# Reordering GpSimd's opening work and placing three attention units one slot later in a fused attention and two-layer kernel

## The chip, the cores and the metric

The kernel runs on one core of a Trainium2 chip. The metric is the device time of one execution, in microseconds (us), lower is better; of several runs the median is quoted.

## What is computed

The inputs q, k, v have the shape 4 batches x 8 heads x 576 positions x 64. Two attentions are added: one over positions averaged by four (144 of them, its output repeated four times), and one over a band, where a query sees only keys less than four positions away. The sum, seen as 2304 tokens x 512, then goes through two layers in turn, each of them two products with a function between them (512 to 2048 and back to 512).

```python
s = scale * np.matmul(qq, kk.transpose(0, 1, 3, 2))   # both attentions, softmax over keys
out_up = np.repeat(sm_attn(q_d, k_d, v_d), 4, axis=2) # q_d, k_d, v_d: means of four positions
out_local = np.matmul(attn, v)                        # attn: softmax of scores masked to |i-j| < 4
x = out_up + out_local                                # then as 2304 x 512
h = x @ w_in;  g = h - np.tanh(h);  x = g @ w_out     # layer 1
h = x @ w2_in; g = h * np.cos(h);   out = g @ w2_out  # layer 2
```

## The kernel before

**The work.** Attention is cut into 28 units (`UNITS`): per batch five local ones of 116 queries and two pooled ones of four heads each. A unit is: scores (TensorE), row maximum (DVE), exponentials with their sums (ACT), guard, reciprocal and normalising (DVE), transposes (TensorE), their evacuation (`evacuate`, ACT, L728), the product with the values (`mixes`, TensorE) and the gathering of its result into `x` (`gather`, DVE, L945 to L974). The two layers go over six tiles of 384 tokens and 16 chunks of the hidden dimension, so 96 steps a layer. A step s is `hidden(s)`, 12 matmuls (L594), a function of it (ACT L750, DVE L992 for g), the split of g into a high part (`g_hi`, ACT L761) and a low part (`g_lo`, DVE L999), and `contract(s)`, 12 matmuls (L623). Each product is made of three, high x high, high x low and low x high, so x (`xh`, `xl`, DVE L980) and the weights (`wi_hi`, `wi_lo`, `wo_hi`, `wo_lo`) are split too.

**The stages.** Units 0 to 5 are worked off first, on their own. The others run between the matmuls of layer 1: step s of the loop has two places, 2s ahead of `hidden(s+2)` and 2s+1 ahead of `contract(s)`. `start_of(u)` gives the place of unit u's scores, every fifth place, with a shift by one from unit 19 and another from unit 25. A local unit's scores share a place with the mixing of the unit before; its transposes come one place ahead of its own mixing. Every engine's program is written out in the same order of steps and places.

**End of a tile.** After step 16t+15 the four accumulators of `contract` are copied to `stage` (`evacuate_out`): j = 0, 1 by ACT (L769) in the pass of that step, ahead of its odd place, j = 2, 3 by DVE (L1031) at the head of the next pass, ahead of its even place. The next `contract` may write accumulator j only when its copy is done. Then SP stores the tile.

**GpSimd (POOL) at the start.** It sums queries and keys by four for most blocks of batch 0 (`sums_of_block`, L1151 and L1153), issues a load that adds the fourth values into `vd` (L1202, it waits for the first load of `vd`), copies the last sums (L1210), adds two loaded sets of values (L1216), adds these to `vd` (L1221, `v_added`), and splits the four first chunks of `w_in` (L1225, L1229), then the rest of them (L1232). All of this is in the order of its program. TensorE's first pooled scores (L509) wait for the sums, its first pooled mixing (L557) for `v_added`. The step after needs the split weights (`lo_first`).

Of the kernel before, what the change touches and what calls it, by code (L numbers as in the profile page):

```python
# [13 lines left out]
P = 128  # L14
# [7 lines left out]
KC = DM // P  # L22
# [38 lines left out]
FIRST = 6  # L61
# [63 lines left out]
def after(count):  # L125
    return count + CREDIT


def build(nc, qkx, vx, qkf, v4, w_in, w_out, w2_in, w2_out, const, out):
    with ExitStack() as ctx:  # L130
        sem = lambda name: ctx.enter_context(nc.semaphore(name))
# [4 lines left out]
        def at(name, offset, shape, dt):  # L136
            return nc.alloc_sbuf_tensor_at(name, shape, dt, offset=origin + int(offset * KB))
# [9 lines left out]
        wi_raw = at("wi_raw", 0, [P, WG * KC, 512], F32)  # L147
# [25 lines left out]
        vd = at("vd", 196.5, [P, DM + P], F32)  # L173
        pair_sums = [at(f"pair_sums{i}", 101 + i, [P, 2 * PAIRS, 16, 2], F32) for i in range(2)]
        pair_sums_v = [at(f"pair_sums_v{i}", 170 + i, [P, 2 * PAIRS, 16, 2], F32) for i in range(2)]
        v_other, v_third = (at(f"v_other{i}", 96 + 2.5 * i, [P, DM + P], F32) for i in range(2))
# [13 lines left out]
        pair_summed, qk_summed, v_added = sem("pair_summed"), sem("qk_summed"), sem("v_added")  # L190
        qk_accumulated, v_accumulated = sem("qk_accumulated"), sem("v_accumulated")
        qk_ld = [sem(f"qk_ld{i}") for i in range(5)]
        v_ld = [sem(f"v_ld{i}") for i in range(5)]
        wi_ld = [[sem(f"wi_ld{m}_{n}") for n in range(WG)] for m in range(2)]
        wo_ld = [[sem(f"wo_ld{m}_{n}") for n in range(WG)] for m in range(2)]
        x2_ld = [sem(f"x2_ld{i}") for i in range(2)]
        y_stored, stored = sem("y_stored"), sem("stored")
# [101 lines left out]
        def wi_hi_of(n, kc):  # L299
            return wi_hi[:, n * KC + kc, :]  # L300

        def four_terms(u, hf, sums):

            n = UNITS[u][2]
            g0, gn, at_ = GROUPS[2 * n + hf]
            four = qk[LBUF[u]][:, :].rearrange("p (a h k) -> p a h k", a=2 * PAIRS, h=2)[:, :, hf, at_:at_ + FACTOR * gn]
            four = four.rearrange("p a (g e o) -> p a g e o", e=2, o=2)
            whole = qkd[:, 0:2 * PAIRS * SD].rearrange("p (a s) -> p a s", s=SD)
            return sums[hf][:, :, 0:gn, :], (four[:, :, :, :, 0], four[:, :, :, :, 1]), whole[:, :, g0:g0 + gn]
# [3 lines left out]

        def start_of(u):

            return 5 * (u - FIRST) - 2 + (u - FIRST >= 13) + (u - FIRST >= 19)

        def beside(u):

# [2 lines left out]
        def mix_at(u):  # L322
            return start_of(u + 1) if beside(u + 1) else start_of(u) + 4

        SCORES_AT = {start_of(u): u for u in range(FIRST + 1, NU)}
        TRANSPOSE_AT = {mix_at(u) - 1: u for u in range(FIRST, NU)}
        MIX_AT = {mix_at(u): u for u in range(FIRST, NU)}
# [6 lines left out]
        def _(sp):  # L334
# [23 lines left out]

            def load_wi(m, n, w):
                for c in range(KC):  # L360
                    sp.dma_start(wi_raw[:, n * KC + c, :], w[c * P:(c + 1) * P, n * 512:(n + 1) * 512]).then_inc(wi_ld[m][n], 16)

            def load_wo(m, n, w):
                sp.dma_start(wo_raw[n][:, :, :], w[n * 512:(n + 1) * 512, :].rearrange("(c p) n -> p c n", p=P)).then_inc(wo_ld[m][n], 16)
# [28 lines left out]
            load_v(2)  # L393
            load_v(3)
            load_wi(0, 0, w_in)
            load_wo(0, 0, w_out)
            load_v(FIRST)
            load_wi(0, 1, w_in)

            sp.wait_ge(qk_summed_v, after(2))  # L400
# [738 lines left out]
        def _(gp):  # L1139
# [3 lines left out]
            TT = nc.gpsimd.tensor_tensor  # L1143
            pieces = iter(range(1, 8 * WG * KC))

            def sums_of_block(u, before, halves=(0, 1)):

                gp.wait_ge(qk_ld[LBUF[u]], 16)
                for i, hf in enumerate(halves):
                    two, pairs_of, out_of = four_terms(u, hf, pair_sums)  # L1150
                    TT(two, *pairs_of, ALU.add).then_inc(pair_summed, 1)  # L1151
                    gp.wait_ge(pair_summed, after(before + i + 1))
                    TT(out_of, two[:, :, :, 0], two[:, :, :, 1], ALU.add).then_inc(qk_summed, 1)  # L1153
# [44 lines left out]

            sums_of_block(2, 2, (0,))

            gp.wait_ge(v_first, 16)
            gp.dma_start(vd[:, :], v4[0, 3], accum_op=ALU.add).then_inc(v_accumulated, 16)  # L1202

            sums_of_block(3, 3, (1, 0))
            sums_of_block(FIRST, 5, (1, 0))

            gp.wait_ge(qk_summed, after(7))
# [6 lines left out]
            for h in range(2):  # L1214
                cols = slice(320 * h, 320 * (h + 1))
                TT(v_other[:, cols], v_other[:, cols], v_third[:, cols], ALU.add).then_inc(pair_summed, 1)  # L1216
            gp.wait_ge(pair_summed, after(9))
            gp.wait_ge(v_accumulated, 16)
            for h in range(2):
                cols = slice(320 * h, 320 * (h + 1))  # L1220
                TT(vd[:, cols], vd[:, cols], v_other[:, cols], ALU.add).then_inc(v_added, 1)  # L1221

            gp.wait_ge(wi_ld[0][0], 16 * KC)
            for c in range(KC):
                nc.gpsimd.tensor_scalar(wi_hi_of(0, c), wi_raw[:, c, :], 1.0, 1.0, ALU.mult, ALU.mult).then_inc(hi_gp, 1)  # L1225
                gp.wait_ge(hi_gp, after(next(pieces)))
                for q in range(2):
                    cols = slice(q * P, (q + 1) * P)
                    TT(wi_lo[:, c, cols], wi_raw[:, c, cols], wi_hi_of(0, c)[:, cols].bitcast(F32), ALU.subtract).then_inc(lo_first, 1)  # L1229
# [75 lines left out]
```

## Time and profile before

| | |
|---|---|
| median of 3 runs | 890.59 us |
| lowest and highest | 889.15 and 890.75 us |
| the profiled execution's own time | 890.65 us |
| its span, first to last instruction | 888.4 us |
| TensorE matmuls busy | 876.5 us, 99% of the span |
| DVE, ACT, POOL busy | 524.6, 359.9, 144.5 us |
| mean granted TensorE clock | 0.998 of full speed |

The profiled execution's time is 2.25 us more than its span, for what lies outside the first and last instruction. An engine counts as busy while an instruction is in it; matmuls overlap, so the start of one to the start of the next is their pace, and the duration in a row is longer than that. "idle" in brackets is the time the engine stood still before the row, with what ended it.

### The profile page before, as it was taken

To read this page: it belongs to the slowest core of one execution; us is meant where nothing else is said; L and a number is where in the kernel's file an instruction comes from. 1 tells how busy PE (TensorE), PEld (TensorE's weight loads), DVE (VectorE), ACT (ScalarE), POOL (GpSimd) and SP (SyncE) were. 2 spreads that over 40 slices of the span, in tenths; PEclk is the share of its full clock that TensorE was granted. 3 is DMA by queue.
4 is the path that set the end of the run, shared out by engine and by line. 5 is a ranking of instruction groups with operands and counts; after the bars stand their busy time and mean duration, and the time that the engine had idled before them with its cause. 6 is when DMAs were issued, how large, how long until landed. Compare 5 with 4: busy or idle time off the path is not lost.

```text
span 888.4 us, 15449 instructions
## 1 busy us (share of the span) xinstructions
PE 876.5 (99%) x6105; PEld 819.8 (92%) x6105; DVE 524.6 (59%) x1074; ACT 359.9 (41%) x987; POOL 144.5 (16%) x167
## 2 busy tenths in 40 slices
PE   8999999999999999999999999999999999999998
PEld 6799999999998999999999999998999999999896
DVE  6754555445544532232254976876776776786775
ACT  6653445335433422222223543443443443443433
POOL 5879011001100000000499500000000000000000
PEclk9999999999999999999999999999999999999999
DMA  9971166016700200210342310010010100000000
GB/s 322 331 186 70 60 172 161 2 42 180 160 14 24 85 1 1 72 36 1 133 141 95 119 36 1 37 36 1 37 36 0 37 1 1 36 1 1 36 0 37
DMA packets 25464, 60.86 MB, mean 69 GB/s; under 512 B 2224, under 2 KB 5424, under 8 KB 25392
## 3 DMA queue, kind: packets, MB, share of 16 engines
q1 hardware_dynamic: 22656, 50.70, 16.5%
q0 software_dynamic: 2736, 9.18, 5.8%
q8 instruction: 48, 0.79, 0.4%
q14 instruction: 24, 0.20, 0.1%
HBM read 50.43 MB, written 9.44 MB: 67 GB/s over the span
## 4 chain that ended last, share of the span: by engine, by line
PE 96%; DVE 1%; DMA 1%; POOL 1%; ACT 0%; issue 0%; SPq 0%; DVEq 0%; POOLq 0%
PE ps L594 45%; PE ps L623 22%; PE ps L642 22%; PE ps L539 1%; PE ps L497 1%; PE ps L520 1%; DMA vd<-v_in 1%; PE ps L512 1%; PE ps L524 1%; PE ps L557 0%; PE ps L561 0%; PE ps L552 0%; DVE ps L864 0%; POOL pair_sums L1151 0%; ACT ps L715 0%
## 5 line engine op out<-in xcount | busy, mean ns | idle before, releaser
L594 PE MATMUL ps<-xh,wi_hi 128*128 128x384 f32 x768 | 261.2, 340 | 0.7 <-issue 0.4
L594 PE MATMUL ps<-xh,wi_lo 128*128 128x384 f32 x768 | 258.6, 337 | 0.0
L594 PE MATMUL ps<-xl,wi_hi 128*128 128x384 f32 x768 | 258.1, 336 | 0.0
L594 PEld LDWEIGHTS ps<-xh,wi_hi 128*128 128x128 f32 x768 | 144.7, 188 | 6.7 <-DVE xl L980 0.5
L594 PEld LDWEIGHTS ps<-xl,wi_hi 128*128 128x128 f32 x768 | 144.8, 188 | 4.0
L594 PEld LDWEIGHTS ps<-xh,wi_lo 128*128 128x128 f32 x768 | 144.7, 188 | 0.0
L761 ACT ACTIVATE gh<-rem 128x384 fp32r<-128x384 f32 x96 | 50.5, 526 | 213.3 <-PE ps L642 142.1
L992 DVE TENSOR_TENSOR ps<-ps,fn 128x384 f32<-128x384 f32 x96 | 54.3, 565 | 138.7 <-ACT fn L750 138.6
L623 PE MATMUL ps<-gh,wo_hi 128*128 128x384 f32 x384 | 130.8, 341 | 1.9 <-DVE stage L1031 1.9
L623 PE MATMUL ps<-gl,wo_hi 128*128 128x384 f32 x384 | 128.5, 335 | 0.0
L623 PE MATMUL ps<-gh,wo_lo 128*128 128x384 f32 x384 | 128.4, 334 | 0.0
L642 PE MATMUL ps<-wo_hi,gl 128*128 128x512 f32 x288 | 113.9, 396 | 0.0
L642 PE MATMUL ps<-wo_lo,gh 128*128 128x512 f32 x288 | 113.7, 395 | 0.0
L642 PE MATMUL ps<-wo_hi,gh 128*128 128x512 f32 x288 | 111.9, 389 | 0.0
L750 ACT ACTIVATE fn<-ps 128x384 f32<-128x384 f32 x96 | 49.7, 517 | 136.4 <-PE ps L594 136.4
L1007 DVE TENSOR_SCALAR fn<-ps 128x384 f32<-128x384 f32 x96 | 53.4, 556 | 65.9 <-PE ps L594 65.9
L715 ACT ACTIVATE ps<-ps,stats 128x64 f32<-128x64 f32 (+1 forms) x196 | 55.2, 351 | 81.0 <-DVE stats L870 81.0
L999 DVE TENSOR_TENSOR gl<-ps,gh 128x384 fp32r<-128x384 f32 x96 | 53.5, 558 | 41.8 <-ACT gh L761 41.6
L623 PEld LDWEIGHTS ps<-gh,wo_hi 128*128 128x128 f32 x384 | 72.1, 188 | 3.4 <-DVE stage L1031 2.2
L623 PEld LDWEIGHTS ps<-gl,wo_hi 128*128 128x128 f32 x384 | 72.1, 188 | 0.1
L623 PEld LDWEIGHTS ps<-gh,wo_lo 128*128 128x128 f32 x384 | 72.1, 188 | 0.0
L761 ACT ACTIVATE gh<-ps 128x384 fp32r<-128x384 f32 x96 | 48.6, 506 | 56.4 <-DVE ps L992 55.9
(119 smaller groups left out, 1062.6 us busy)
## 6 DMA issues: line engine op xcount, KB each, us to landing
qk<-qkx_in SPq DMA_DIRECT2D x20, 512.0 KB, 5.2
wi_raw<-w_in_in SPq DMA_DIRECT2D x32, 256.0 KB, 4.6
wo_raw<-w_out_in SPq DMA_DIRECT2D x8, 1024.0 KB, 9.0
qkd<-qkf_in POOLq DMA_DIRECT2D x9, 640.0 KB, 7.3
vb<-vx_in SPq DMA_DIRECT2D x20, 256.0 KB, 3.8
y_between<-stage SPq DMA_DIRECT2D x6, 768.0 KB, 4.9
x<-y_between SPq DMA_DIRECT2D x6, 768.0 KB, 4.8
out<-stage SPq DMA_DIRECT2D x18, 256.0 KB, 2.2
```

The lines of the kernel that those rows point to most:

```text
L497: mm = MM(ps[rows, bank + hf, c0 + pair * KW:c0 + (pair + 1) * KW], qb[i][window, cols], kb[i][window, cols], start=True, stop=True)
L512: mm = MM(slot_of(u, head_slot(u, h4)), qd[rows, pair, 0:QF], kd[rows, pair, :], start=True, stop=True)
L520: mm = nc.tensor.transpose(ps[:, bank + pair // 2, (pair % 2) * P:(pair % 2 + 1) * P], p_u[:, pair * P:(pair + 1) * P], eye_f)
L594: mm = MM(ps[:, h_bank(s), 0:NT], w, xx[:, kc, :], start=(n == 0), stop=(n == last))
L623: mm = MM(ps[:, j, 0:NT], w[:, c % 4, cols], gg[:, :], start=(first and n == 0), stop=(last and n == 2))
L642: mm = MM(ps[:, out_bank(t, j), :], gg[:, cols], w[:, c % 4, :], start=(first and n == 0), stop=(last and n == 2))
L715: e = nc.scalar.activation(slot_of(u, c), slot_of(u, c), ACT.Exp, scale=scale, bias=negmax[:, u % 2, c:c + 1], accum_out=sums_of(u)[:, c:c ...
L750: nc.scalar.activation(fn[s % 2][:, :], ps[:, h_bank(s), 0:NT], ACT.Tanh).then_inc(f_done, 1)
L761: nc.scalar.activation(gh[s % 3][:, :], place_of_g(s), ACT.Copy).then_inc(gh_done, 1)
L992: nc.vector.tensor_tensor(place_of_g(s), h, fn[s % 2][:, :], ALU.subtract).then_inc(g_done, 1)
L999: nc.vector.tensor_tensor(gl[s % 3][:, :], place_of_g(s), gh[s % 3][:, :].bitcast(F32), ALU.subtract).then_inc(gl_done, 1)
L1007: nc.vector.tensor_scalar(fn[s % 2][:, :], ps[:, h_bank(s), 0:NT], 1.0 / TWO_PI, MAGIC, ALU.mult, ALU.add).then_inc(u_done, 1)
```

## The change

Three parts. (1) `sums_of_block(3, ...)` moves ahead of the accumulating load of `vd` on POOL. (2) The first four chunks of `w_in` get a semaphore each (`wi_first`), and POOL splits chunks 0 and 1 ahead of the sum into `vd`, chunks 2 and 3 behind it. (3) In `start_of` the second shift, for units 25 to 27, is two rather than one: their places go from 95, 100, 105 to 96, 101, 106.

```diff
--- before.py
+++ after.py
@@ -192,6 +192,7 @@
         qk_ld = [sem(f"qk_ld{i}") for i in range(5)]
         v_ld = [sem(f"v_ld{i}") for i in range(5)]
         wi_ld = [[sem(f"wi_ld{m}_{n}") for n in range(WG)] for m in range(2)]
+        wi_first = [sem(f"wi_first{c}") for c in range(KC)]
         wo_ld = [[sem(f"wo_ld{m}_{n}") for n in range(WG)] for m in range(2)]
         x2_ld = [sem(f"x2_ld{i}") for i in range(2)]
         y_stored, stored = sem("y_stored"), sem("stored")
@@ -313,7 +314,7 @@
 
         def start_of(u):
 
-            return 5 * (u - FIRST) - 2 + (u - FIRST >= 13) + (u - FIRST >= 19)
+            return 5 * (u - FIRST) - 2 + (u - FIRST >= 13) + 2 * (u - FIRST >= 19)
 
         def beside(u):
 
@@ -358,7 +359,8 @@
 
             def load_wi(m, n, w):
                 for c in range(KC):
-                    sp.dma_start(wi_raw[:, n * KC + c, :], w[c * P:(c + 1) * P, n * 512:(n + 1) * 512]).then_inc(wi_ld[m][n], 16)
+                    sp.dma_start(wi_raw[:, n * KC + c, :], w[c * P:(c + 1) * P, n * 512:(n + 1) * 512]).then_inc(
+                        wi_first[c] if (m, n) == (0, 0) else wi_ld[m][n], 16)
 
             def load_wo(m, n, w):
                 sp.dma_start(wo_raw[n][:, :, :], w[n * 512:(n + 1) * 512, :].rearrange("(c p) n -> p c n", p=P)).then_inc(wo_ld[m][n], 16)
@@ -1198,10 +1200,10 @@
 
             sums_of_block(2, 2, (0,))
 
+            sums_of_block(3, 3, (1, 0))
+
             gp.wait_ge(v_first, 16)
             gp.dma_start(vd[:, :], v4[0, 3], accum_op=ALU.add).then_inc(v_accumulated, 16)
-
-            sums_of_block(3, 3, (1, 0))
             sums_of_block(FIRST, 5, (1, 0))
 
             gp.wait_ge(qk_summed, after(7))
@@ -1214,14 +1216,16 @@
             for h in range(2):
                 cols = slice(320 * h, 320 * (h + 1))
                 TT(v_other[:, cols], v_other[:, cols], v_third[:, cols], ALU.add).then_inc(pair_summed, 1)
-            gp.wait_ge(pair_summed, after(9))
-            gp.wait_ge(v_accumulated, 16)
-            for h in range(2):
-                cols = slice(320 * h, 320 * (h + 1))
-                TT(vd[:, cols], vd[:, cols], v_other[:, cols], ALU.add).then_inc(v_added, 1)
-
-            gp.wait_ge(wi_ld[0][0], 16 * KC)
+
             for c in range(KC):
+                if c == 2:
+
+                    gp.wait_ge(pair_summed, after(9))
+                    gp.wait_ge(v_accumulated, 16)
+                    for h in range(2):
+                        cols = slice(320 * h, 320 * (h + 1))
+                        TT(vd[:, cols], vd[:, cols], v_other[:, cols], ALU.add).then_inc(v_added, 1)
+                gp.wait_ge(wi_first[c], 16)
                 nc.gpsimd.tensor_scalar(wi_hi_of(0, c), wi_raw[:, c, :], 1.0, 1.0, ALU.mult, ALU.mult).then_inc(hi_gp, 1)
                 gp.wait_ge(hi_gp, after(next(pieces)))
                 for q in range(2):
```

In the rows below the changed kernel's line numbers are two (some four to six, on POOL) higher than before for the same instruction.

On POOL, around the accumulating load: before,

```order
L1153 TENSOR_TENSOR qkd<-pair_sums_94 128x8x15
L1202 DMA vd<-v_in 128x640
L1151 TENSOR_TENSOR pair_sums_95<-qk_84 128x8x28
L1153 TENSOR_TENSOR qkd<-pair_sums_95 128x8x14
L1151 TENSOR_TENSOR pair_sums_94<-qk_84 128x8x30
L1153 TENSOR_TENSOR qkd<-pair_sums_94 128x8x15
```

and now (`qk_84` is block 3):

```order
L1155 TENSOR_TENSOR qkd<-pair_sums_94 128x8x15
L1153 TENSOR_TENSOR pair_sums_95<-qk_84 128x8x28
L1155 TENSOR_TENSOR qkd<-pair_sums_95 128x8x14
L1153 TENSOR_TENSOR pair_sums_94<-qk_84 128x8x30
L1155 TENSOR_TENSOR qkd<-pair_sums_94 128x8x15
L1206 DMA vd<-v_in 128x640
```

The load is issued four instructions later; what follows it is as before. Further on, on POOL around the sum into `vd`: before,

```order
L1216 TENSOR_TENSOR v_other_98<-v_other_98,v_other_99 128x320 x2
L1221 TENSOR_TENSOR vd<-vd,v_other_98 128x320 x2
L1225 TENSOR_SCALAR wi_hi<-wi_raw 128x512
L1229 TENSOR_TENSOR wi_lo<-wi_raw,wi_hi 128x128 x2
L1225 TENSOR_SCALAR wi_hi<-wi_raw 128x512
```

and now:

```order
L1218 TENSOR_TENSOR v_other_98<-v_other_98,v_other_99 128x320 x2
L1229 TENSOR_SCALAR wi_hi<-wi_raw 128x512
L1233 TENSOR_TENSOR wi_lo<-wi_raw,wi_hi 128x128 x2
L1229 TENSOR_SCALAR wi_hi<-wi_raw 128x512
L1233 TENSOR_TENSOR wi_lo<-wi_raw,wi_hi 128x128 x2
L1227 TENSOR_TENSOR vd<-vd,v_other_98 128x320 x2
```

Six instructions, the splits of two chunks, now stand between the two sums. On DVE, at the end of tile 2, where unit 25's scores (L862 to L883) and the gathering of unit 24 (L972, L974) stand: before,

```order
L972 TENSOR_TENSOR x<-x,ps 128x2x232
L974 COPY x<-ps 128x2x280
L862 TENSOR_TENSOR ps<-ps,mask_r 128x2x256
L864 TENSOR_REDUCE ps<-ps 128x8
L870 TENSOR_SCALAR stats<-ps 128x8
L877 TENSOR_SCALAR stats<-ps 128x8
L883 RECIPROCAL stats<-stats 128x8
L999 TENSOR_TENSOR gl_75<-ps,gh_72 128x384
L900 TENSOR_TENSOR pr_all<-ps,stats 128x2x4x64
L1031 COPY stage<-ps 128x384 x2
```

and now:

```order
L1001 TENSOR_TENSOR gl_75<-ps,gh_72 128x384
L1033 COPY stage<-ps 128x384 x2
L974 TENSOR_TENSOR x<-x,ps 128x2x232
L976 COPY x<-ps 128x2x280
L864 TENSOR_TENSOR ps<-ps,mask_r 128x2x256
L866 TENSOR_REDUCE ps<-ps 128x8
L872 TENSOR_SCALAR stats<-ps 128x8
L879 TENSOR_SCALAR stats<-ps 128x8
L885 RECIPROCAL stats<-stats 128x8
L994 TENSOR_TENSOR ps<-ps,fn_77 128x384
```

The two copies to `stage` now stand ahead of the unit's work instead of behind it, and the next g (L994, L992 before) behind it. ACT's evacuation of unit 24 (L728, 128x640) goes at the same place from ahead of its own two copies to `stage` to right behind them, and TensorE's transposes and mixing of units 24 to 27 and scores of 25 to 27 each go one place on. SP's store of tile 2 goes ahead of the loads of unit 26.

## Rows read from the trace of the kernel before

**Rows 1.** The page, part 4: the chain that ended last, shares by engine.

```profile
PE 96%; DVE 1%; DMA 1%; POOL 1%; ACT 0%; issue 0%; SPq 0%; DVEq 0%; POOLq 0%
```

**Rows 2.** Waits from 60 to 889 us, TensorE: total us, times, longest.

```profile
PE ps L623 <- DVE stage L1031: 1.9, 1, 1.9
```

**Rows 3.** Stretches: length, busy us (instructions) by engine, granted clock, DMA share, GB/s.

```profile
core 0: us, PE busy (x) PEld busy (x) DVE busy (x) ACT busy (x) POOL busy (x), PEclk, DMA share, GB/s
20.00:24.00 4.00, 2.52 (x51) 1.95 (x47) 3.82 (x13) 2.74 (x15) 3.83 (x8) 1.00 1.05 400
284.60:286.00 1.40, 1.40 (x7) 1.40 (x6) 0.56 (x1) 0.29 (x1) 0.00 (x0) 0.53 0.00 0
```

**Rows 4.** Timeline, TensorE, 280 to 289 us: start, us, then the instruction, [idle before].

```profile
280.36 0.33 PE L623 MATMUL ps<-gh,wo_hi 128*128 128x384 f32 x1
...
283.48 0.44 PE L623 MATMUL ps<-gh,wo_hi 128*128 128x384 f32 x1 [1.91 <-DVE stage L1031]
...
284.63 0.46 PE L594 MATMUL ps<-xh,wi_hi 128*128 128x384 f32 x1
...
288.28 0.60 PE L520 MATMUL ps<-eye_r,pr_all 128*128 128x128 f32 x4
```

**Rows 5.** Timeline, DVE and ACT, 272 to 284 us.

```profile
272.51 0.71 ACT L728 ACTIVATE pr_all<-ps 128x640 f32<-128x640 f32 x1 [1.01 <-PE ps L524]
...
276.84 0.73 DVE L974 COPY x<-ps 128x560 f32<-128x560 f32 x1
...
282.88 1.01 DVE L1031 COPY stage<-ps 128x384 f32<-128x384 f32 x2
```

**Rows 6.** Timeline around place 64, the end of tile 1, 194 to 207 us.

```profile
196.06 0.59 ACT L728 ACTIVATE pr_all<-ps 128x512 f32<-128x512 f32 x1
...
196.70 0.69 PE L539 MATMUL ps<-pr_all,vb 64*64 64x58 f32 x32
...
204.45 0.56 DVE L999 TENSOR_TENSOR gl<-ps,gh 128x384 fp32r<-128x384 f32 x1
...
206.60 0.42 PE L594 MATMUL ps<-xh,wi_hi 128*128 128x384 f32 x1
```

**Rows 7.** The chain in order of time, 180 to 220 us: start, us, engine line.

```profile
202.24 2.08 PE ps L594 x12
```

**Rows 8.** Timeline, POOL, 10 to 23 us.

```profile
10.68 1.02 POOL L1202 DMA_DIRECT2D vd<-v_in  x1 [1.16 <-DMA vd<-v_in]
...
13.74 0.54 POOL L1151 TENSOR_TENSOR pair_sums<-qk 128x208 f32<-128x208 f32 x1
...
15.83 0.56 POOL L1210 TENSOR_SCALAR qkd<-qkd 64x64 f32<-64x64 f32 x2
...
19.58 1.69 POOL L1221 TENSOR_TENSOR vd<-vd,v_other 128x320 f32<-128x320 f32 x2 [1.43 <-DMA vd<-v_in]
21.23 0.62 POOL L1225 TENSOR_SCALAR wi_hi<-wi_raw 128x512 fp32r<-128x512 f32 x1
...
22.77 0.62 POOL L1225 TENSOR_SCALAR wi_hi<-wi_raw 128x512 fp32r<-128x512 f32 x1
```

**Rows 9.** Timeline, TensorE, 15 to 26 us.

```profile
16.64 0.45 PE L509 MATMUL ps<-qkd 128*32 128x144 f32 x8 [0.45 <-POOL qkd L1210]
...
25.19 0.66 PE L557 MATMUL ps<-pt,vd 128*64 128x128 f32 x8
```

**Rows 10.** Issues at 3.1 (qk, block 3), 7.6 (wi_raw, chunk 1), 10.7: us to landing.

```profile
qk<-qkx_in SPq DMA_DIRECT2D x1, 512.0 KB, 6.5
...
wi_raw<-w_in_in SPq DMA_DIRECT2D x1, 256.0 KB, 11.6
...
vd<-v_in POOLq DMA_DIRECT2D x1, 320.0 KB, 8.8
```

**Rows 11.** Instructions of vd, 0 to 60 us: issue to landing.

```profile
DMA to landing us min/median/max: 5.0/7.8/11.0
```

**Rows 12.** Line L980, all 48; then timeline, 28 to 30 us, DVE and TensorE.

```profile
L980 DVE TENSOR_TENSOR xl<-x,xh x48: 546/550/1505, 27.8 to 795.4; 128x384 fp32r<-128x384 f32 x48
...
28.45 1.08 DVE L980 TENSOR_TENSOR xl<-x,xh 128x384 fp32r<-128x384 f32 x1
...
29.58 0.44 PE L594 MATMUL ps<-xh,wi_hi 128*128 128x384 f32 x1 [0.20 <-DVE xl L980]
```

## Prediction, made before the changed kernel was run

> **What bounds the kernel now.** I read the chain of waits first: TensorE is 96% of it [rows 1]. A change on GpSimd (POOL), ACT or DVE is therefore worth what it takes out of TensorE's standstills, and nothing else. Next, TensorE's own waits behind the opening: from 60 us to the end there is just one of over a microsecond, 1.9 us for DVE's copy to `stage` [rows 2]. Then the granted clock over the stretches around it: 1.00 nearly everywhere, but 0.53 in the 1.4 us after that wait [rows 3], which is the 1.2 GHz level instead of 2.4. Last, the opening by its timelines: TensorE waits 0.45 us for POOL's sums [rows 9], and POOL itself stands still twice, 1.16 us until the first load of `vd` is there and 1.43 us until its accumulating load is [rows 8]. Against that the changed order is read, part by part. I count from the profiled execution, 890.65 us (span 888.4 and 2.25 around it), 0.06 above the median of the three runs, so no correction between them is needed.
>
> **Units 25 to 27 one place on.** This is the large term. Undisturbed, 12 matmuls of 384 columns take 2.08 us [rows 7]. The `contract` that opens tile 3 starts at 280.36, so the next `hidden` was due at 282.44; it starts at 284.63 [rows 4]. The standstill costs 2.19 us. Its cause is DVE's order: at place 95 DVE has unit 24's gathering and all of unit 25's row work ahead of its two copies, which therefore start only at 282.88 [rows 5], while accumulator 2 is wanted at 281.40. Then comes the second part: that `hidden` runs from 284.63 to 288.28, 3.65 us instead of 2.08, with the clock at half in it [rows 3, 4]. The fall costs 1.57 us. Together 3.76 us. In the changed order the copies stand right behind the last `contract` of tile 2, with the unit's mixing, its scores and a whole `hidden` (2.08 us) to cover 1.01 us of copying [rows 5, 7]. Both parts go.
>
> What is late next? The kernel has the same pattern one tile earlier: unit 19's scores stand at place 64, behind the copies of tile 1, and TensorE waits for nothing there of any size [rows 2]. Two things differ at place 96, because the unit that is mixed there, 24, is a pooled one.
> - ACT now evacuates the transposed rows behind its own copies to `stage`. At place 64 this evacuation ends at 196.65 and TensorE's mixing starts at 196.70 [rows 6]: no slack. For unit 24 it has 640 columns, 0.71 us against 0.59 [rows 5, 6]. So TensorE waits 0.12 us. Bounds: 0 to 0.2.
> - DVE's gathering has a second piece, 0.73 us [rows 5], ahead of the next g. At place 64 the low part of that g is ready at 204.45 + 0.56 = 205.01, and the `hidden` that waits for it starts at 206.60 [rows 6]: 1.59 us to spare, 0.86 when 0.73 is taken off. Nothing, while those 0.86 us last.
>
> Units 26 and 27 at places 101 and 106 fall as units 20 and 21 do at 69 and 74 relative to their tile's start, where no wait shows. SP's store of tile 2 goes ahead of unit 26's loads, whose own wait, for unit 25's scores, comes later than the copies. Nothing. Term: -3.76 + 0.12 = **-3.64 us**.
>
> **Block 3's sums ahead of the accumulating load.** Block 3 lands 6.5 us after 3.1, at 9.6 [rows 10], when POOL goes idle (10.68 - 1.16 = 9.52), so the 1.16 us fill with work. A block takes 13.74 to 15.83, 2.09 us [rows 8]. All sums are ready about 1.0 us earlier, and TensorE, which waited 0.45 us for them, is ready at 16.19: it gains **0.45 us** [rows 9], the rest is lost to its own previous work. Everything of units 3 to 5 up to 29.58 hangs on those scores through short waits between TensorE, DVE and ACT, so I let 0.45 pass whole; if some other cover catches it, the least is 0.
>
> The price: the load is issued at 9.6 + 2.1 = 11.7 rather than 10.68 and lands, with the same 8.8 us [rows 10], at 20.5 instead of 19.5.
>
> **Two splits ahead of the values' sum.** POOL, done with the sums at 15.4 (16.39 before), adds the two loaded sets, the same shape as the 1.69 of the later sum, and comes free at 17.1. Chunk 1 of `w_in` was issued at 7.6 and lands 11.6 later, at 19.2 [rows 10]; a split takes 22.77 - 21.23 = 1.54 us [rows 8]. So both splits are done at 20.8, just behind the landing of `vd`, and the sum, 1.69 us, ends at 22.5, against 21.2 before. Who waits for it is the mixing at 25.19 [rows 9], now 24.74: 2.2 us of cover are left of 4. Cost nothing. All four splits end at 22.5 + 3.1 = 25.6 instead of 27.4; neither of the first two nor of the last two was waited for. What TensorE does wait for at 29.58 is DVE's second `xl` [rows 12].
>
> That one is the unknown. It took 1.08 us where the median of 48 is 0.55 [rows 12], while POOL was splitting beside it. POOL's four last pieces now run from about 25.6 to 28.6, the `xl` from 28.0, so POOL is still in its last piece. Bounds: the whole excess of 0.53 goes, or none of it. I take **0.10 us**, near none, since the overlap stays. The Trainium skill (SBUF — State Buffer, "SBUF: two separate sides") says that GpSimd and a DVE instruction with two SBUF inputs lock each other out for a whole instruction. By that rule the `xl` either waits a piece out or doesn't, and the start would give 0.98 or 0.45 us rather than 0.55; the trace agrees as far as 1.08 against 0.55 goes.
>
> **Sum.** 890.65 - 3.64 - 0.45 - 0.10 = 886.46, rounded **886.5 us**. That is 0.46% less; about 0.2%, 1.8 us, is what a measurement of this kernel can tell from no change.
>
> **Rivals.**
> - *The clock falls once anyway.* The denser opening, or some short wait, could cost the half-speed stretch that tile 3 no longer pays. For it: the three runs of before lie at 889.15 and 890.6 to 890.75, and the gap of 1.5 us is just about the 1.57 of one slow stretch, so a fall seems to depend on the run. Against: with TensorE busy 2.52 us of 4 in the opening the clock stayed at 1.00 [rows 3]. Time: 886.46 + 1.57 = 888.0. The Trainium skill (TensorE: Matmul & The Clock Gate, "What's actually happening") says that the activity monitor runs free of the program, so that one and the same idle time can be punished or not; that speaks for this rival, and no run here separates it yet.
> - *The stall only moves.* DVE has 0.86 us to spare at the `hidden` behind unit 24's gathering. If its row work comes 3 us late there, TensorE stands some 2.2 us and the clock falls again: 886.46 + 3.76 = 890.2, no change. Against: every duration on that path is from place 64's own rows.
> - *The values' sum comes too late (slower than before).* The mixing at 24.74 waits for it. The load must land by 24.74 - 1.69 = 23.05. If it lands d later, TensorE stands for d and the clock falls, another 1.57. Against a gain of 4.19 it decides from d = 2.6: the load landing at 25.7, 14 us after its issue, the sum ready at 27.4 instead of 22.5. The slowest load of `vd` took 11.0 [rows 11], which would be in time still, barely. With d = 3.5 the time would be 890.65 - 4.19 + 3.5 + 1.57 = 891.5.
> - *The opening gives nothing* (sums ready earlier, TensorE no earlier): 887.0, inside the forecast's own range.
>
> **How the numbers follow.** Forecast 0.82, with 885.7 to 887.4 of its own (the `xl`'s excess gone, the ACT wait at 0, and the opening's gain at 0). Clock falls anyway 0.09, stall moves 0.05, values too late 0.02; 0.02 for what I don't see, half of it slower. The range reaches to the first rival and leaves the others out: 885.6 to 888.2. Faster by over 0.2% (under 888.8): 0.82 + 0.09, rounded to 0.91. Within 0.2%: 0.06. Slower: 0.03.
>
> **What would show it.** Right: no wait of TensorE's for `stage` and no stretch of halved clock near 280 us; a wait of about 0.1 us at L541 or L559, the mixing of unit 24, for ACT; L511 starting at 16.2 without a wait; `vd`'s sum ending near 22.5; POOL idle briefly for chunk 0 or 1 rather than for `vd` alone. Wrong: a PEclk under 1.00 anywhere behind 30 us; a wait of over 0.3 us at the mixing of unit 24 or the `hidden` two steps on; L559's first use near 24.7 waiting for POOL; or `hidden(0)` no earlier than 29.5 although L511 is.

## The result, and the profile after

| | before | after |
|---|---|---|
| median | 890.59 us | 886.87 us |
| lowest and highest, 7 runs each | 889.15 to 890.83 | 886.41 to 887.39 |
| the profiled execution | 890.65 us, span 888.4 | 886.87 us, span 884.6 |
| mean granted TensorE clock in it | 0.998 | 1.000 |

After against before the ratio is 0.9967 (95%: 0.9957 to 0.9977), some 2.9 us less: faster by more than the 0.2% that can be told from no change. The medians differ by 3.7 us; before's runs come in two groups, near 889.2 (three of these seven) and near 890.7 (four), and its median fell into the upper one. The forecast of 886.5 is 0.4 us off, inside its range.

The page of the changed kernel: busy time by engine (part 1), then the chain that ended last (part 4).

```profile
PE 875.3 (99%) x6105; PEld 818.8 (93%) x6105; DVE 523.9 (59%) x1074; ACT 359.6 (41%) x987; POOL 144.3 (16%) x167
...
PE 98%; DVE 1%; ACT 0%; issue 0%; POOL 0%; POOLq 0%; ACTq 0%
```

TensorE's share of the chain rose from 96 to 98% [rows 1], and the span fell by 3.8 us. Where it came out is read at the two places of the change. At the end of tile 2 the waits view for TensorE, 40 to 889 us, has no entry left (it leaves out the shortest waits), where before it had 1.9 us for DVE's copy [rows 2]. Stretches of the changed kernel around that place (columns as in [rows 3]):

```profile
276.00:280.00 4.00, 3.87 (x62) 3.14 (x61) 3.10 (x6) 0.87 (x2) 0.00 (x0) 1.00 0.18 75
280.00:283.00 3.00, 3.00 (x19) 3.00 (x19) 1.08 (x3) 1.81 (x15) 0.00 (x0) 1.00 1.00 322
283.00:286.00 3.00, 3.00 (x19) 3.00 (x18) 2.52 (x6) 1.68 (x7) 0.00 (x0) 1.00 0.04 15
```

TensorE is busy throughout and the clock is 1.00, where it was 0.53 [rows 3]. The chain in order of time there (start, us, what):

```profile
274.31 0.55 PE ps L625 x3
...
274.94 0.48 ACT stage L771
...
275.79 0.71 ACT pr_all L730
...
276.54 0.66 PE ps L559 x8
...
278.20 2.30 PE ps L596 x12
280.50 2.08 PE ps L625 x12
282.58 2.08 PE ps L596 x12
```

The last `contract` of tile 2 starts at 274.31 and would end 2.08 later, at 276.39; the mixing of unit 24 starts at 276.54. So 0.15 us are left of it, for ACT, whose evacuation now stands behind its own copy to `stage`. The `contract` that opens tile 3 and the `hidden` behind it take 2.08 each. DVE's row there, from its timeline:

```profile
277.38 1.01 DVE L1033 COPY stage<-ps 128x384 f32<-128x384 f32 x2
278.32 0.64 DVE L974 TENSOR_TENSOR x<-x,ps 128x464 f32<-128x464 f32 x1
278.88 0.73 DVE L976 COPY x<-ps 128x560 f32<-128x560 f32 x1
```

The copies end at 278.4, 2.1 us ahead of the `contract` at 280.50; before, they began at 282.88 [rows 5], with that `contract` under way since 280.36 [rows 4].

In the opening, POOL's timeline of the changed kernel, 9 to 29 us:

```profile
9.51 0.57 POOL L1153 TENSOR_TENSOR pair_sums<-qk 128x224 f32<-128x224 f32 x1
...
11.50 1.01 POOL L1206 DMA_DIRECT2D vd<-v_in  x1
...
14.64 0.56 POOL L1212 TENSOR_SCALAR qkd<-qkd 64x64 f32<-64x64 f32 x2
...
17.67 0.62 POOL L1229 TENSOR_SCALAR wi_hi<-wi_raw 128x512 fp32r<-128x512 f32 x1 [0.72 <-DMA wi_raw<-w_in_in]
...
20.73 1.68 POOL L1227 TENSOR_TENSOR vd<-vd,v_other 128x320 f32<-128x320 f32 x2
...
25.44 3.53 POOL L1236 TENSOR_TENSOR wi_lo<-wi_raw,wi_hi 128x256 fp32r<-128x256 f32 x4
```

Block 3's sums fill the 1.16 us in which POOL waited for `vd`, the sums are complete at 15.2 instead of 16.4, and the values' sum ends at 22.4. TensorE's timeline, 5 to 30 us:

```profile
5.05 0.77 PE L487 MATMUL ps<-mask_r,eye_r 128*128 128x256 f32 x2
5.75 1.53 PE L493 MATMUL ps<-qk 64*64 64x64 f32 x32
...
16.02 0.69 PE L541 MATMUL ps<-pt,vb 64*64 64x58 f32 x32 [0.70 <-ACT pt L730]
16.64 0.45 PE L511 MATMUL ps<-qkd 128*32 128x144 f32 x8
...
25.18 0.66 PE L559 MATMUL ps<-pt,vd 128*64 128x128 f32 x8
...
29.45 0.44 PE L596 MATMUL ps<-xh,wi_hi 128*128 128x384 f32 x1 [0.20 <-DVE xl L982]
```

The pooled scores (L511) no longer wait for POOL, and yet start at 16.64 as before [rows 9]. TensorE itself is late. The same two rows of before, and the mixing ahead of its pooled scores:

```profile
5.18 0.47 PE L485 MATMUL ps<-mask_r,eye_r 128*128 128x256 f32 x2 [0.17 <-DMA qk<-qkx_in]
5.59 1.15 PE L491 MATMUL ps<-qk 64*64 64x64 f32 x32
...
15.50 0.69 PE L539 MATMUL ps<-pt,vb 64*64 64x58 f32 x32 [0.71 <-ACT pt L728]
```

The first scores took 1.53 us instead of 1.15 and the two transposed masks 0.77 instead of 0.47, the same instructions on the same data: in this execution TensorE came up to its full pace later, and L541 follows 0.52 us late. That this goes with the execution and not with the changed order is seen further down, where one program shows both paces. So in the one pair of profiled executions the opening gave 29.58 - 29.45 = 0.13 us, and the end of tile 2 gave 2.19 + 1.57 - 0.15 = 3.61. Together 3.74 of the 3.8 us.

### The profile page after: what moved, and what is told of

Same layout as the page of the kernel before. It is cut to its first block, busy times and chain, and to the rows that moved or that the text cites. A ratio compares the mean times of both kernels' runs of the same rounds, so it can differ in the third digit from the quotient of the medians.

```text
span 884.6 us, 15449 instructions
## 1 busy us (share of the span) xinstructions
PE 875.3 (99%) x6105; PEld 818.8 (93%) x6105; DVE 523.9 (59%) x1074; ACT 359.6 (41%) x987; POOL 144.3 (16%) x167
## 3 DMA queue, kind: packets, MB, share of 16 engines
q1 hardware_dynamic: 22656, 50.70, 16.4%
## 4 chain that ended last, share of the span: by engine, by line
PE 98%; DVE 1%; ACT 0%; issue 0%; POOL 0%; POOLq 0%; ACTq 0%
PE ps L596 46%; PE ps L625 23%; PE ps L644 23%; PE ps L541 1%; PE ps L522 1%; PE ps L499 1%; PE ps L471 1%; PE ps L526 1%; PE ps L493 1%; PE ps L514 0%; PE ps L559 0%; PE ps L563 0%; PE ps L554 0%; DVE ps L866 0%; DVE x L949 0%
## 5 line engine op out<-in xcount | busy, mean ns | idle before, releaser
L994 DVE TENSOR_TENSOR ps<-ps,fn 128x384 f32<-128x384 f32 x96 | 54.3, 565 | 134.0 <-ACT fn L752 133.9
```

The costliest lines, as they stand in the source:

```text
L994: nc.vector.tensor_tensor(place_of_g(s), h, fn[s % 2][:, :], ALU.subtract).then_inc(g_done, 1)
```

## The experiments

Each kernel was timed together with before on the same chip, which gave 84 more runs of before. 43 lie below 889.8 (median 889.18), 41 above (median 890.88), and the median of all is 889.72. "Lower" and "upper" below mean such groups. The mean granted clock parts them only in the main: it is 0.998 or less in 34 of the 41 upper runs and in none of the lower ones, but 0.999 or 1.000 in the other seven upper runs.

**Before, unchanged.** No edit: is the fall of the clock part of the price of every run?

> The kernel before, unchanged, to see how its runs differ. Runs so far lie in two groups, about 889.15 and 890.6 to 890.8 us. Theory (the wait at the end of tile 2 is followed by a fall of TensorE's clock only in some runs): the runs near 890.7 have a mean granted clock of about 0.998, since 3.65 us at half speed are 0.2% of the span, and those near 889.15 one of 0.999 to 1.000, and the groups are 1.5 us apart. Rival (the groups come from when the clock rises in the opening, worth some 0.5 us): the clock doesn't follow the groups, or they are 0.5 apart.

Measured: 890.39 us, ratio 1.0005 (0.9996 to 1.0013). Five runs at 888.9 to 889.8 with a mean clock of 1.000, six at 890.4 to 891.1 with 0.998. The profiled execution was of the upper group; its one wait of TensorE's behind 60 us, and stretches behind it:

```profile
PE ps L623 <- DVE stage L1031: 1.9, 1, 1.9
...
283.30:284.00 0.70, 0.70 (x4) 0.70 (x5) 0.70 (x2) 0.00 (x0) 0.00 (x0) 1.00 0.00 0
...
284.50:285.00 0.50, 0.50 (x4) 0.50 (x3) 0.36 (x1) 0.11 (x1) 0.00 (x0) 0.54 0.00 0
285.00:287.00 2.00, 2.00 (x8) 2.00 (x7) 0.20 (x1) 0.00 (x0) 0.00 (x0) 0.50 0.00 0
```

The stall is there, and half the clock (the 1.2 GHz level) behind it: 8 matmuls in 2 us. 3.4 us at half are 0.002 of a mean clock, which is what parts the groups here, and their distance, 1.6 to 1.7 us, is about the 1.57 that I had priced the fall at. But not every run pays it: with these eleven, 40 of 95 runs of before have a mean clock of 0.998 or less.

**The three units alone.**

```diff
-            return 5 * (u - FIRST) - 2 + (u - FIRST >= 13) + (u - FIRST >= 19)
+            return 5 * (u - FIRST) - 2 + (u - FIRST >= 13) + 2 * (u - FIRST >= 19)
```

> Only the third part of the change: units 25 to 27 one place on. Theory (nearly all of the gain is the wait for DVE's copies and the clock's fall behind it): 886.9 to 887.4 us, no wait for the copies to stage near 280 us, clock 1.00 there, a wait of 0.15 us at the mixing of unit 24. TensorE's first pooled scores may wait up to 0.45 us for POOL. Rival (the opening's reordering carries a good part): 888 us or more.

Measured: 888.52, ratio 0.9983 (0.9975 to 0.9992). Five runs lie at 886.9 to 887.4 (median 887.08), seven at 888.4 to 889.1. The lower group stands 2.1 us under before's lower group, which is about the stall of 2.19 less the 0.15 for ACT. Its profile (887.41) has no wait of TensorE's behind 40 us and POOL's wait in the opening:

```profile
PE ps L509 <- POOL qkd L1210: 0.4, 1, 0.4
```

The upper group I had not expected: there is no stall at tile 3 to fall behind. Its mean clock is 1.000 in five of the seven and 0.997 in two. Two more single runs of the same kernel, meant to catch an upper execution in a profile, gave 887.29 and 887.61:

> The third part alone once more, for a trace of a run of its upper group (888.4 to 889.1 us; the trace of the first time fell in the lower one, at 887.4). Theory (the upper group is a fall of TensorE's clock, or a late first rise of it, in the opening, where TensorE stands still for POOL and DVE by turns): in a run of that group the matmuls ahead of 36 us run at half pace for some microseconds longer, and everything behind 40 us is as in the other trace. Rival (something behind place 95): the stages ahead of 270 us take the same time as in the first trace, and the 1.6 us are lost later. In a run of the lower group this look tells nothing.

> As e8_shift_look, a second try for a trace of the upper group: a longer opening by some 1.6 us with matmuls at half pace (theory), or a loss behind 270 us (rival).

Neither was of the upper group, so they decide nothing about it. They do show something else. TensorE's first scores in the first run of this kernel (887.41), then in the last (887.61):

```profile
5.81 1.15 PE L491 MATMUL ps<-qk 64*64 64x64 f32 x32
...
5.71 1.85 PE L491 MATMUL ps<-qk 64*64 64x64 f32 x32
```

The program is the same; only the execution differs, and TensorE's L539 follows at 15.72 and at 16.31.

**The opening alone** (parts 1 and 2, places as before; the edit is against the changed kernel).

```diff
-            return 5 * (u - FIRST) - 2 + (u - FIRST >= 13) + 2 * (u - FIRST >= 19)
+            return 5 * (u - FIRST) - 2 + (u - FIRST >= 13) + (u - FIRST >= 19)
```

> Only the first two parts: POOL's reordering of the opening, places as before. Theory (the opening's gain is 0 to 0.45 us, the whole of it only where TensorE arrives at the first pooled scores early): 890.1 to 890.6 us in runs with the clock's fall, 888.7 to 889.1 without; the wait for the copies to stage (about 1.9 us) is there again, and that of the first pooled scores for POOL is gone. Rival (the opening counts whole, with more behind it): 0.6 us or more below the kernel before, run by run.

Measured: 888.90, ratio 0.9989 (0.9980 to 0.9997). Ten runs at 888.2 to 889.4, one at 890.5, and a mean clock of 0.999 or 1.000 in all eleven, that one too. Wait and stretch of its profile (888.90), as above:

```profile
PE ps L625 <- DVE stage L1033: 1.9, 1, 1.9
...
285.00:287.00 2.00, 2.00 (x15) 1.97 (x14) 0.27 (x1) 0.26 (x1) 0.00 (x0) 1.00 0.00 0
```

The same stall of 1.9 us, and the clock stays at 1.00. So the stall's length alone does not decide whether the clock falls. By the mean clock none of these eleven runs paid for a fall, against 18 of the 46 runs of before taken with them. Against before's lower group the opening gives 0.3 us.

**The stall filled.** Before, with 11 matmuls that are overwritten by the next ones put into the first `contract` of tile 3, ahead of accumulator 1's own, so that TensorE works where it stood.

```diff
+                        if s == 3 * FC and j == 1:
+                            for _ in range(11):
+                                MM(ps[:, j, 0:NT], hi[:, c % 4, cols], g_hi[:, :], start=True, stop=True)
                         for n, (w, gg) in enumerate(((hi, g_hi), (lo, g_hi), (hi, g_lo))):
```

> The kernel before with 11 further matmuls of 384 columns in the contraction that opens tile 3, ahead of accumulator 1's own (which starts anew, so the result is unchanged). They take 11 x 0.173 = 1.9 us, the length of the wait for the copies. Theory (the clock falls because TensorE stands still there): no wait of over 0.3 us, the clock stays at 1.00 behind it, and the time is 890.7 - 1.57 = 889.1 us in every run, as the wait's own 2.1 us are only filled. Rival (the slow stretch has another cause): clock about 0.5 near 285 us again and 890.7 us.

Measured: 889.18, ratio 0.9997 (0.9988 to 1.0005); nine runs at 888.9 to 889.4, two at 890.8, with a mean clock of 0.999 or 1.000 in all eleven. TensorE's timeline of it:

```profile
280.98 2.07 PE L622 MATMUL ps<-gh,wo_hi 128*128 128x384 f32 x11
...
284.75 0.33 PE L594 MATMUL ps<-xh,wi_hi 128*128 128x384 f32 x1
...
286.83 0.38 PE L520 MATMUL ps<-eye_r,pr_all 128*128 128x128 f32 x2
```

The time of the stall is spent all the same (the `hidden` starts at 284.75; it was 284.63), but that `hidden` takes 2.08 us instead of 3.65. Hence two prices that can be paid apart: 2.2 for the wait, 1.57 for the fall behind it. That it was the filling that kept the clock up is not shown: the opening alone kept it in eleven runs with the stall left open, and before's own lower group lies at the same 889.2.

**The places as before, the copies in DVE's idle time.** Is it DVE's order that made the stall, or the place? Opening as in the changed kernel, units 25 to 27 at 95, 100, 105; at place 95 DVE does the two copies between the row maximum and the guard, where it waits for ACT anyway. Against the changed kernel, beside the line of `start_of` shown last:

```diff
                     maximum(now)
+                    if place == 95:
+                        evacuate_out(2)
                     guard(now)
...
-                if s > 0 and s % FC == 0:
+                if s > 0 and s % FC == 0 and s != 48:
                     evacuate_out(s // FC - 1)
```

> The changed kernel with units 25 to 27 back at places 95, 100 and 105, but DVE's two copies to stage of tile 2 placed in its own idle time there, between unit 25's row maximum and its guard, where it waits 2.28 us for ACT. Theory (what stalls TensorE is only that the copies stand behind unit 25's row work): no wait for stage near 280 us, no fall of the clock, no wait of 0.15 us at the mixing of unit 24; 886.9 us, within 0.3 of the changed kernel. Rival (place 95 costs in another way too, or the guard, now behind the copies, makes the low part of g late): a wait of over 0.5 us at a matmul between 276 and 290 us, 887.5 us or more.

Measured: 886.86, ratio 0.9958 (0.9945 to 0.9972), beside the changed kernel's 886.87 and 887.07. DVE's timeline (profile of 886.45):

```profile
278.52 1.02 DVE L1033 COPY stage<-ps 128x384 f32<-128x384 f32 x2
280.88 0.17 DVE L879 TENSOR_SCALAR stats<-ps 128x8 f32<-128x8 f32 x1 [1.35 <-ACT ps L717]
```

The copies end at 279.5, TensorE waits for nothing there (the mixing of unit 24 follows its `contract` at once too), and DVE stands idle for 1.35 us more. The order on DVE was the whole cause of the stall; moving three units is one way to mend it, these four lines another.

**The changed kernel again, and with either half of the opening.** First unchanged:

> The changed kernel, unchanged, for more runs of it. Of the kernel with the third part alone, 7 of 12 runs lay near 888.4 to 889.1 and 5 near 886.9 to 887.4 us; of the whole change all 7 so far lay at 886.4 to 887.4. Theory (the opening's reordering is what keeps a loss of some 1.6 us out of about half the runs): 886.4 to 887.4 in nearly all runs again. Rival (that second group is of the chip or of chance, and the first 7 runs were lucky): several runs near 888.5 to 889.

Then part 3 with part 1 alone (before's program with the load behind block 3's sums), and part 3 with part 2 alone. The edit of the first, against before and beside the line of `start_of`; the second is the changed kernel with these lines the other way round:

```diff
+            sums_of_block(3, 3, (1, 0))
             gp.wait_ge(v_first, 16)
             gp.dma_start(vd[:, :], v4[0, 3], accum_op=ALU.add).then_inc(v_accumulated, 16)
-            sums_of_block(3, 3, (1, 0))
```

> The third part and the first: places shifted, block 3's sums ahead of the accumulating load, but all splits behind the values' sum. TensorE's wait for POOL's sums at its first pooled scores is gone. Theory A (that wait is what sets off the second loss): 886.4 to 887.4 in nearly all runs. Theory B (the order of the splits does it): two groups, 886.9 to 887.4 and 888.4 to 889.1, as with the third part alone.

> The third part and the second: places shifted, two splits ahead of the values' sum, but block 3's sums behind the accumulating load. TensorE's wait of up to 0.45 us for POOL's sums stays. Theory A (that wait sets off the second loss): two groups again, with about half of the runs at 888.4 to 889.1. Theory B (the order of the splits does it): 886.9 to 887.4 in nearly all runs.

| of the opening | median, us | ratio to before | runs over 888.0 |
|---|---|---|---|
| both parts | 887.07 | 0.9965 (0.9952 to 0.9978) | 2 of 12 |
| block 3's sums only | 886.74 | 0.9961 (0.9948 to 0.9975) | 0 of 10 |
| splits only | 887.62 | 0.9971 (0.9959 to 0.9982) | 4 of 12 |

The splits ahead of the values' sum (part 2) give nothing: without them the kernel is as fast. What works is part 1. And where it is left out, TensorE's wait of up to 0.5 us for POOL can come back, and runs over 888.0 are frequent: counted over all kernels without the stall, 11 of 26 without part 1 (units alone with its two single runs, and splits only), and 2 of 41 with it (the changed kernel twice, block 3 only, the copies in idle time, and the last kernel below). With the stall it is 47 of 95 runs of before over 889.8, and 1 of 11 with the opening alone.

The limit of 888.0 was set after the runs were seen, and kernels timed together differ less clearly: 4 of 12 against 2 of 22 in the table. The wait by itself doesn't make an upper run either. Three profiled executions of the lower group have it, of the units alone (887.41 and 887.29) and of the splits only (887.23); TensorE's row of the last:

```profile
16.56 0.45 PE L511 MATMUL ps<-qkd 128*32 128x144 f32 x8 [0.46 <-POOL qkd L1212]
```

**The sum last.** The rival that ends slower: the changed kernel with the values' sum behind all the splits.

```diff
             for c in range(KC):
-                if c == 2:
-
-                    gp.wait_ge(pair_summed, after(9))
-                    gp.wait_ge(v_accumulated, 16)
-                    for h in range(2):
...
                 TT(wi_lo[:, c, 256:], wi_raw[:, c, 256:], wi_hi_of(0, c)[:, 256:].bitcast(F32), ALU.subtract).then_inc(wi_split, 1)
+            gp.wait_ge(pair_summed, after(9))
+            gp.wait_ge(v_accumulated, 16)
+            for h in range(2):
...
```

> The changed kernel with the values' sum behind all the splits of the first chunks and of their rest, to measure what a late sum costs. POOL's sum then starts at about 28.7 - 1.7 = 27.0 and ends near 28.7 us, where TensorE wants it at 25.2 (24.7 in early runs), so the mixing of units 4 and 5 stands about 3.5 to 4 us. Theory (TensorE waits one for one, as the prediction's slower rival priced it, d + 1.57 with the clock's fall): 887.0 + 3.6 = 890.6 without a fall, 892.2 with one. Rival (the opening has other slack that takes part of it): under 889.5 us.

Measured: 893.43, ratio 1.0030 (1.0018 to 1.0041), all ten runs at 892.3 to 894.3, their clocks 0.992 to 0.996. TensorE's mixing in the timeline (profile of 892.26), then stretches:

```profile
28.63 1.12 PE L559 MATMUL ps<-pt,vd 128*64 128x128 f32 x8 [2.52 <-POOL vd L1235]
...
24.50:25.00 0.50, 0.26 (x2) 0.22 (x2) 0.50 (x2) 0.43 (x1) 0.48 (x1) 0.61 1.05 389
...
26.20:28.60 2.40, 0.00 (x0) 0.00 (x0) 0.00 (x0) 1.68 (x3) 2.29 (x3) 0.50 1.05 409
...
30.00:34.00 4.00, 4.00 (x57) 2.91 (x49) 2.96 (x5) 1.46 (x3) 0.00 (x0) 0.50 1.05 385
...
34.50:35.00 0.50, 0.50 (x4) 0.50 (x3) 0.19 (x1) 0.50 (x2) 0.00 (x0) 0.65 0.63 234
```

The mixing comes 3.45 us later than the changed kernel's 25.18, and the clock is at half for 10 us, from about 24.7 to 34.8; at tile 3 before it was there for 3.4, from 284.6 to 288.0. The first matmul of `hidden(0)` in the changed kernel's profile, then here:

```profile
28.48 0.41 PE L596 MATMUL ps<-xh,wi_hi 128*128 128x384 f32 x1 [0.23 <-issue]
...
33.90 0.69 PE L596 MATMUL ps<-xh,wi_hi 128*128 128x384 f32 x1
```

It starts 5.42 us later, and that is all that parts the two profiled executions (892.26 and 886.87, 5.39). So 1.97 come on top of the delay of the mixing, between it and `hidden(0)`, with TensorE at half clock. The medians, 893.43 and 887.07, are 6.4 apart; no trace of a run in the middle of this kernel's ten says where its further microsecond goes. So a values' sum that late does make the kernel slower than before, as the rival said, and the fall cost more than the 1.57 that I had taken from tile 3: 1.97 in the execution that can be read. But the order of things is not the rival's: the clock is already down at 24.7, and the standstill of 2.5 us begins at 26.1. The wait can have kept it down; it cannot have brought it down in this execution. Nor had TensorE done less before: from 14 to 24.5 us it was busy 7.63 us, against 7.40 in the changed kernel's profile and 6.93 in before's, both with the clock at 1.00. What brought it down, in a kernel that differs until then in POOL's order only, is open.

In this profile DVE's pair of `xl` runs with POOL idle, since 28.5:

```profile
32.00 1.03 DVE L982 TENSOR_TENSOR xl<-x,xh 128x384 fp32r<-128x384 f32 x2 [0.59 <-ACT xh L746]
```

Without a split beside it the pair takes 1.03 us, each `xl` some 0.55.

**The changed kernel with both remaining waits taken on.** ACT evacuates unit 24 ahead of its copies, and POOL's last piece of the first splits waits until the second `xl` is done.

```diff
                 tanh_of_h(s + AHEAD)
+                attention(2 * s + 1)
                 if s > 0 and s % FC == FC - 1:

                     evacuate_out(s // FC)
-                attention(2 * s + 1)
...
             for c in range(KC):
+                if c == 3:
+                    gp.wait_ge(xl_done, after(2))
                 gp.wait_ge(wi_split, after(c))
```

> The changed kernel with two more moves: ACT evacuates a unit's transposed rows ahead of its copies to stage at the end of a tile, and POOL's last piece of the first splits waits for DVE's second xl. Theory (both waits are what they look like): the wait of 0.15 us at the mixing of unit 24 is gone, the second xl takes 0.55 to 0.7 us instead of 1.10 and TensorE's matmuls behind it start 0.4 to 0.5 us earlier; 886.87 - 0.15 - 0.45 = 886.3 us. Rival (POOL's earlier piece already holds the xl up, or the late piece then hits the third or fourth xl): no more than 0.15 us better.

Measured: 886.14, ratio 0.9953 (0.9936 to 0.9970), seven runs at 886.0 to 886.8; beside the changed kernel's 887.07, timed together with it, it is 0.9 us less, and the fastest kernel of this study. The chain at the end of tile 2, and the pair of `xl` in DVE's timeline:

```profile
273.78 2.10 PE ps L625 x12
275.87 0.59 PE ps L559 x8
...
27.33 1.57 DVE L982 TENSOR_TENSOR xl<-x,xh 128x384 fp32r<-128x384 f32 x2 [0.59 <-ACT xh L746]
```

The mixing follows the `contract` at once, so the 0.15 us are gone. `hidden(0)` starts its second part, the one that waits for the second `xl`, at 28.95, against 29.45 in the changed kernel's profile:

```profile
28.95 0.44 PE L596 MATMUL ps<-xh,wi_hi 128*128 128x384 f32 x1 [0.20 <-DVE xl L982]
```

The pair of `xl` takes the same 1.57 us as in the changed kernel: POOL was in its earlier pieces by then (it started them at 26.64, not 25.44), and holding the last one back freed nothing. That half of the theory was not put to the test. In this execution TensorE was early (L541 at 15.54, 16.02 in the changed kernel's profile) and L511 started at 16.16 without a wait. So of the 0.84 us between the two profiled executions (886.03 and 886.87) 0.50 is there at `hidden(0)`, by an early start of TensorE that no edit made, and 0.15 is ACT's wait. Whether all seven runs started early is not shown. Their medians also differ in what lies outside the first and last instruction: 1.83 to 1.91 us in all seven, 2.17 to 2.31 in every run of the other kernels, which holds 0.4 of the 0.9. Of the 0.9 us only the 0.15 can be put down to an edit.

## Why the prediction was right, and where it was off

**The end of tile 2** was right in each of its steps. The stall of 2.19 us went, and the filled stall shows it as a price of its own; the fall of 1.57 went, and the two groups of before's runs stand 1.6 to 1.7 apart; DVE's order was the cause of the stall. The ACT wait came, 0.15 against 0.12. DVE's 0.86 us of slack held: no `hidden` waited. What I mis-sized is not the term but its frequency: I set the sum against one profiled execution, near the median of three runs, two of them in the upper group. Over 84 runs before's median is 889.72, 0.9 us lower, and half of them are in the lower group. So the change is worth 2.1 us of stall in every run, and about 0.8 on average for the upper group, not 3.76. With the opening's 0.3 that makes 3.2; the means of the runs differ by 3.1 (890.14 over 84 of before, 887.0 over 19 of the changed kernel).

The forecast time of 886.5 does not hang on that, since the fall was in the execution counted from and was taken off again. The size of the gain does, and there chance helped: 4.1 us were forecast, and the medians happened to differ by 3.7 because four of before's seven runs lay in the upper group. The 0.4 us that the time is off lies in the opening: 0.55 was forecast there, 0.13 came out in the profiled execution. The narrow range, 885.7 to 887.4, is wider than its own terms give (885.9 with ACT's wait and the `xl`'s excess gone, 887.1 without the opening's gain and with the longest ACT wait).

**Block 3's sums** did on POOL what I wrote (load issued at 11.5, sums at 15.2, the wait for POOL gone), and the start at 16.2 without a wait is in the trace of the last kernel. But 0.45 us was the size only for an execution in which TensorE comes early. In the profiled one of the changed kernel it was late by 0.52, and the step gave 0.13 at `hidden(0)`; between the lower groups of runs it gives 0.3. That it would also go with fewer runs in the upper group I did not see.

**Two splits ahead of the values' sum** cost nothing: the sum ended at 22.4, forecast 22.5, and the mixing at 25.18 did not wait. The first two splits were done at 20.7, forecast 20.8. They bring nothing either. **The second `xl`** kept all of its excess, 1.09 us against 1.08 before and a median of 0.56 in this stretch, with POOL's pieces (25.44 to 29.0) still beside it; my 0.10 should have been 0. The Trainium skill (SBUF — State Buffer, "SBUF: two separate sides") has GpSimd and a two-input DVE instruction exclude each other; the trace agrees in kind: the pair takes 1.57 us beside POOL's splits in the changed kernel's profile, and 1.03 with POOL idle in the profile with the sum last. So my bound of 0.53 for the excess was right, and what I left open was only whether POOL would be done in time; it was not.

**The rivals.** "The clock falls once anyway" did not occur in the profiled run of the changed kernel (mean clock 1.000); 2 of its 19 runs lie near where it would put them, 888.09 and 888.20, but both with a mean clock of 1.000, so by the clock they are not that rival either. "The stall only moves" did not. "The values' sum comes too late" needs far more than the change does, and then costs more than I had said. The Trainium skill (TensorE: Matmul & The Clock Gate, "What's actually happening") has the activity monitor run free of the program. The trace agrees as far as it goes, without showing the reason: the same 1.9 us stall was followed by half the clock in both profiles of before and by the full clock in that of the opening alone, and by the mean clock only 40 of before's 95 runs had the fall.

**What stays open.** Why kernels without part 1, in which TensorE can wait for POOL at 16.6 us, have more runs that are some 1.2 to 1.6 us longer, with and without the stall of tile 3 and often at a mean clock of 1.000. The trace of such a run without the stall was not caught, and the wait is there in runs of the lower group too. That the wait shifts TensorE's work against whatever sets the clock is only argued, and would not explain the upper runs at full clock. Also open are what brought the clock down at 24.7 us with the sum last, and why the last kernel's median is 0.75 us lower beyond ACT's wait.

## What to carry to other kernels

On an engine whose program is one fixed order, put a copy that frees an accumulator ahead of work that nobody waits for soon, or into a gap in which the engine waits anyway; a long row of small work ahead of it stops TensorE at the next tile. Price such a stall as two terms, the wait and the slower clock that may follow, and look at a dozen runs or more before taking the second as paid every time: by the mean clock it was paid in 40 of 95. Filling a stall with throwaway matmuls did not save the wait, and that it saved the clock is not shown; only the reordering saved both.

## What the runs showed that I had not expected

- The same program (the units alone) comes up to TensorE's full pace at different times: 32 small matmuls at the start took 1.85 us in one execution and 1.15 in another, and what hung on them was 0.6 us late at 16 us. The granted clock in the profile reads 1.00 in both.
- A stall of 1.9 us was followed by a lower mean clock (0.998 or less) in 40 of before's 95 runs, and in none of 11 when nothing but GpSimd's work in the first 25 us was reordered, 260 us earlier. One of those eleven was in the upper group all the same, at a mean clock of 1.000.
- The lower clock lasted three times as long in the opening (24.7 to 34.8 us, with the sum last) as at tile 3 (3.4 us), and TensorE was busy all through the second half of it (4.00 of 4 us from 30 to 34).
- The clock does not fall at once: in the profile of before, run again, it was still 1.00 when TensorE had been back at work from 283.3 to 284.0, and 0.54 from 284.5 to 285.0. With the sum last it was down 1.4 us before the long standstill. A stretch of half clock is therefore not proof that the wait next to it is the cause.
- A DVE instruction of 0.55 us took 1.09 with GpSimd's splits beside it: the second `xl` of the changed kernel, against the pair's 1.03 with GpSimd idle.
